# Start-up of a fused attention and mixture-of-experts kernel: order of the loads, of the gate matmuls, and who computes the low parts of x

**Profiler page.** One profiled execution on the slowest core, in us unless ns is written; L12 is line 12 of the kernel. 1 busy time (PEld: TensorE's weight loads), 2 busy tenths in 40 slices (PEclk: granted clock), 3 DMA queues, 4 the chain that ended last, 5 costly groups with the idle time before them and its releaser, 6 DMA issues.

```text
span 1981.7 us, 31517 instructions
## 1 busy us (share of the span) xinstructions
PE 1941.8 (98%) x10738; PEld 1748.6 (88%) x10738; DVE 1116.6 (56%) x1847; ACT 715.8 (36%) x1516; POOL 519.3 (26%) x596
## 2 busy tenths in 40 slices
PE   7889999999999999999999999999999989999999
PEld 6779999999988999998999889998999879988888
DVE  7666665554555545555555555455554576666665
ACT  5533222222332332222223222233233455555554
POOL 5332252222222222222222222222222342222220
PEclk9999999999999999999999999999999999999999
DMA  7110000000000000000000000000000000000002
GB/s 277 35 43 22 22 22 22 21 21 21 21 21 21 32 26 27 21 21 21 21 21 21 21 21 21 21 21 21 21 32 25 8 22 22 21 21 21 21 21 95
DMA packets 19865, 61.39 MB, mean 31 GB/s; under 512 B 2672, under 2 KB 2672, under 8 KB 19824
## 3 DMA queue, kind: packets, MB, share of 16 engines
q1 hardware_dynamic: 19824, 60.84, 9.0%
HBM read 56.12 MB, written 4.72 MB: 31 GB/s over the span
## 4 chain that ended last, share of the span: by engine, by line
PE 93%; DVE 2%; issue 1%; ACT 1%; POOL 1%; DMA 0%; SPq 0%; POOLq 0%; DVEq 0%; ACTq 0%
PE first_banks L504 37%; PE bank L504 6%; PE bank L521 5%; PE bank L522 5%; PE bank L534 5%; PE bank L526 5%; PE bank L535 5%; PE bank L536 5%; PE last_banks L534 3%; PE last_banks L535 3%; PE last_banks L536 3%; PE last_banks L522 3%; PE last_banks L521 3%; PE last_banks L526 3%; DVE x_sum L1085 1%
## 5 line engine op out<-in xcount | busy, mean ns | idle before, releaser
L504 PE MATMUL first_banks<-x_hi,w_hi 128*128 128x384 f32 x1440 | 487.8, 339 | 10.3 <-ACT h_raw L800 6.0
L504 PE MATMUL first_banks<-x_hi,w_lo 128*128 128x384 f32 x1440 | 485.0, 337 | 0.0
L504 PE MATMUL first_banks<-x_lo,w_hi 128*128 128x384 f32 x1440 | 483.9, 336 | 0.0
L800 ACT ACTIVATE h_raw<-first_banks 128x384 f32<-128x384 f32 x360 | 176.5, 490 | 730.1 <-PE first_banks L504 728.4
L1102 DVE TENSOR_TENSOR h_raw<-first_banks,h_raw 128x384 f32<-128x384 f32 x240 | 133.7, 557 | 375.7 <-PE first_banks L504 375.3
L331 POOL TENSOR_TENSOR w_sum<-raw 128x256 f32<-128x256 f32 x40 | 29.5, 739 | 1115.3 <-PE first_banks L504 1101.3
L1120 DVE SCALAR_TENSOR_TENSOR acc<-bank,route,acc 128x512 f32<-128x512 f32 x336 | 240.3, 751 | 125.8 <-PE bank L536 125.8
L504 PEld LDWEIGHTS first_banks<-x_hi,w_hi 128*128 128x128 f32 x1440 | 271.0, 188 | 20.3 <-ACT h_raw L800 6.5
L504 PEld LDWEIGHTS first_banks<-x_lo,w_hi 128*128 128x128 f32 x1440 | 271.1, 188 | 5.6
L504 PEld LDWEIGHTS first_banks<-x_hi,w_lo 128*128 128x128 f32 x1440 | 270.8, 188 | 0.0
L809 ACT ACTIVATE h_hi<-h_raw 128x384 fp32r<-128x384 f32 x288 | 151.2, 526 | 207.0 <-DVE h_raw L1102 207.0
(11 more groups left out here) (112 smaller groups left out, 2986.0 us busy)
## 6 DMA issues: line engine op xcount, KB each, us to landing
raw<-in_w_up SPq DMA_DIRECT2D x40, 512.0 KB, 3.2
raw<-in_w_down SPq DMA_DIRECT2D x40, 512.0 KB, 3.3
qk<-in_q_k SPq DMA_DIRECT2D x18, 512.0 KB, 4.7
v_rows<-in_v SPq DMA_DIRECT2D x18, 256.0 KB, 3.7
out<-acc SPq DMA_DIRECT2D x18, 256.0 KB, 2.0
gate_w<-in_w_gate SPq DMA_DIRECT2D x1, 16.0 KB, 5.0
```

The costliest lines, as they stand in the source:

```text
L504: mm = nc.tensor.matmul(up_ps[s], w[:, s, kk, :], xs[:, s, kk, :], start=first and s in (M1, M2, M5), stop=kk == 1 and w is w1_lo, skip_gr ...
L800: nc.scalar.activation(h_raw[:, to[0], to[1], :], src, ACT.Copy).then_inc(fork_done, 1)
```

**Timings so far.**

- time, median of 3: 1983.61 us (1982.02 to 1984.99)
- time of the profiled execution: 1983.61 us
- span of its profile: 1981.7 us
- TensorE (PE) busy: 1941.8 us, 98%
- VectorE (DVE) busy: 1116.6 us, 56%
- ScalarE (ACT) busy: 715.8 us, 36%
- GpSimd (POOL) busy: 519.3 us, 26%
- PE busy in 0 to 20 us / 20 to 40 / 40 to 60: 9.66 / 18.15 / 15.44 us
- PE busy in 60 to 80 us / 80 to 100 / 100 to 120: 18.75 / 19.20 / 12.99 us
- DVE busy in 40 to 60 us / 60 to 80 / 80 to 100: 19.10 / 19.68 / 5.38 us

**Task.**

```python
scores = scale * np.matmul(q_c, k_c.transpose(0, 1, 2, 4, 3))   # chunks of 64
scores = scores - np.max(scores, axis=-1, keepdims=True)
attn = np.exp(scores)
attn = attn / (np.sum(attn, axis=-1, keepdims=True) + 1e-09)
x = np.matmul(attn, v_c)                                        # -> (2304, 512)
logits = x @ w_gate
P = np.exp(logits - logits.max())
for _ in range(8):
    P /= P.sum(1, keepdims=True) + 1e-09
    P /= P.sum(0, keepdims=True) + 1e-09
    P *= N / E
for e in range(E):
    out += P[:, e:e + 1] * (np.maximum(x @ w1[e], 0.0) @ w2[e])
h = out @ w_in
y = np.where(h > 0.0, h, np.exp(np.minimum(h, 0.0)) - 1.0) @ w_out
```

**Change tried.** The loads of q/k and v of a tile are issued side by side, tile by tile, from the fifth tile on. The low parts M5, M6, M3 and M7 of the first two pairs move from VectorE to GpSimd. The gate matmuls of blocks 2 to 5, their turns, copies and logits move to later places, those of blocks 2 and 3 behind step 1, those of blocks 4 and 5 into step 2; the conversion of the second group's weights is split around the maximum over partitions, and the exponential of the routing is issued in step 3 in place of step 4.

```diff
--- before.py
+++ after.py
@@ -67,8 +67,8 @@
 
 SUM_ORDER = [[M5, M6, M3, M7]] * 3 + [[M5, M6, M7, M3]] * 3
 X_ORDER = [PRODUCTS["first"], PRODUCTS["first"], PRODUCTS["relu"]] + [[M1, M2, M4, M5, M7, M6, M3]] * 3
-LOWS_POOL = [[M1, M2, M4], [M1, M2, M4], [M1, M5, M2, M4]] + [[M1, M2, M4, M5, M7]] * 3
-LOWS_DVE = [[M5, M6, M3, M7], [M5, M6, M3, M7], [M6, M3, M7]] + [[M6, M3]] * 3
+LOWS_POOL = [PRODUCTS["first"], PRODUCTS["first"], [M1, M5, M2, M4]] + [[M1, M2, M4, M5, M7]] * 3
+LOWS_DVE = [[], [], [M6, M3, M7]] + [[M6, M3]] * 3
 BAL = 8
 FIRST_BALANCE = 4
 
@@ -288,11 +288,9 @@
             sp.dma_start(raw2[:, :, :], w_down[0, :, :, :]).then_inc(raw2_loaded, 16)
             load_v(2)
             load_v(3)
-            for i in range(TILES):
-                if i + DEPTH < TILES:
-                    load_qk(i + DEPTH)
-                if i >= DEPTH:
-                    load_v(i)
+            for i in range(DEPTH, TILES):
+                load_qk(i)
+                load_v(i)
                 if i == 8:
                     sp.dma_start(gate_w[:, :, :], w_gate.rearrange("(k p) e -> p k e", p=P)).then_inc(gate_loaded, 16)
             sp.wait_ge(gate_done, BLOCKS)
@@ -410,9 +408,13 @@
             x_low(0, M2)
             norm(8)
             norm(9)
+            x_low(0, M5)
             norm(10)
+            x_low(0, M6)
             norm(11)
+            x_low(0, M3)
             norm(12)
+            x_low(0, M7)
             norm(13)
             x_low(0, M4)
             x_low(1, M1)
@@ -423,21 +425,27 @@
             nc.gpsimd.memset(gate_wide[:, :, :].bitcast(F32), 0.0).then_inc(gate_zero, 1)
             pool.wait_ge(gate_loaded, 16)
             nc.gpsimd.tensor_tensor(gate_d[:, :, :], gate_w[:, 2:4, :], gate_w[:, 0:2, :], ALU.subtract).then_inc(gate_diff, 1)
+            x_low(1, M5)
             pool.wait_ge(gate_hi_done, 2)
             nc.gpsimd.tensor_tensor(gate_wide[:, 0:KT, EXPERTS:2 * EXPERTS], gate_w[:, :, :],
                                     gate_wide[:, 0:KT, 0:EXPERTS].bitcast(F32), ALU.subtract).then_inc(gate_lo_done, 1)
             nc.gpsimd.tensor_tensor(gate_wide[:, KT:6, EXPERTS:2 * EXPERTS], gate_d[:, :, :],
                                     gate_wide[:, KT:6, 0:EXPERTS].bitcast(F32), ALU.subtract).then_inc(gate_lo_done, 1)
+            x_low(1, M6)
             norm(15)
+            x_low(1, M3)
             norm(16)
+            x_low(1, M7)
             norm(17)
             x_low(1, M4)
             for s in LOWS_POOL[2]:
                 x_low(2, s)
 
-            convert(1, 2, "relu")
+            w1_sums(1, 2, "relu")
             pool.wait_ge(part_max_done, 1)
             nc.gpsimd.partition_all_reduce(all_max, part_max, P, bass.bass_isa.ReduceOp.max).then_inc(all_max_done, 1)
+            w1_lows(1)
+            w2_lows(1)
             for g in range(1, GPE):
                 convert(g + 1, PAIRS * g + 2, "relu")
             pool.wait_ge(balance, BAL * SINKHORN_STEPS + 1)
@@ -606,8 +614,9 @@
                     pe.wait_ge(soft_done, TILES)
                 if b in (2, 3):
                     pe.wait_ge(logits_done, b - 1)
+                    pe.wait_ge(acc_done, 8 + b)
                 if b in (4, 5):
-                    pe.wait_ge(acc_done, 6 + b)
+                    pe.wait_ge(logits_done, b - 1)
                     x_split(2, M5)
                     x_split(2, M4)
                     x_split(2, M2)
@@ -676,26 +685,25 @@
                         pe.wait_ge(const_ready, 2)
                         gate_of(0)
                         gate_of(1)
-                    if n == 1 and s == M7:
+                    if n == 1 and s == M4:
                         gate_turn(0)
                         gate_turn(1)
-                    if n == 1 and s == M4:
-                        gate_of(2)
-                        gate_of(3)
                 return after
 
             step(0, 0, 0, "first", x_new=0, rounds=ROUND_OF[0], ahead=round_begin(0), after=round_end(0))
-            def gates_1():
-                gate_turn(2)
-                gate_turn(3)
-                pe.wait_ge(logits_done, 4)
-
-            step(1, 0, 1, "first", x_new=1, rounds=ROUND_OF[1], ahead=round_begin(1), after=round_end(1), before_close=gates_1)
-            gate_of(4)
-            gate_of(5)
+            step(1, 0, 1, "first", x_new=1, rounds=ROUND_OF[1], ahead=round_begin(1), after=round_end(1),
+                 before_close=lambda: pe.wait_ge(logits_done, 2))
+            gate_of(2)
+            gate_of(3)
 
             def gates_2(s):
                 if s == M5:
+                    gate_turn(2)
+                    gate_turn(3)
+                if s == M7:
+                    gate_of(4)
+                    gate_of(5)
+                if s == M4:
                     gate_turn(4)
                     gate_turn(5)
 
@@ -964,24 +972,27 @@
             high(1, H22, "first")
             x_copy(17)
             high(1, H21, "first")
+            for s in X_ORDER[2]:
+                x_high(2, s)
             gate_copy(2)
             gate_copy(3)
-            for s in X_ORDER[2]:
-                x_high(2, s)
-            gate_copy(4)
-            gate_copy(5)
-
-
-            relu_step(2)
+
+
+            def gates_2(where):
+                if where == "high12":
+                    gate_copy(4)
+                    gate_copy(5)
+
+            relu_step(2, after=gates_2)
             convert(1, 2)
 
             def route_exp(where):
-                if where == "fork11":
+                if where == "fork12":
                     act.wait_ge(neg_max_done, 1)
                     nc.scalar.activation(route_flat, logits_flat, ACT.Exp, bias=neg_max).then_inc(balance, 1)
 
             for n in range(PAIRS, PAIRS * GPE):
-                relu_step(n, after=route_exp if n == FIRST_BALANCE else none)
+                relu_step(n, after=route_exp if n == PAIRS else none)
                 if n % PAIRS == 2:
                     convert(n // PAIRS + 1, n)
             with act.Fori(GPE, MOE_GROUPS - 1) as g:
@@ -1218,19 +1229,15 @@
             x_sums(0, (M5, M6))
             softmax_tail(8)
             softmax_head(10)
-            x_low(0, M5)
             softmax_tail(9)
             x_sums(0, (M3,))
             softmax_head(11)
-            x_low(0, M6)
             softmax_tail(10)
             x_sums(0, (M7,))
             softmax_head(12)
-            x_low(0, M3)
             softmax_tail(11)
             join(0, H11, up_c, M2, 1, "first")
             softmax_head(13)
-            x_low(0, M7)
             softmax_tail(12)
             low(0, H11, "first")
             softmax_head(14)
@@ -1249,29 +1256,23 @@
                 add_tile(0, 0, i, "first")
 
 
-            x_low(1, M5)
             x_sums(1, (M3,))
             softmax_head(15)
-            x_low(1, M6)
             x_sums(1, (M7,))
             softmax_head(16)
-            x_low(1, M3)
             softmax_tail(15)
             join(1, H11, up_c, M2, 1, "first")
             softmax_head(17)
-            x_low(1, M7)
             softmax_tail(16)
             low(1, H11, "first")
             softmax_tail(17)
             join(1, H12, up_b, M3, 3, "first")
             join(1, H22, up_a, M7, 2, "first")
             low(1, H12, "first")
+            low(1, H22, "first")
             logits_of(0)
             logits_of(1)
-            low(1, H22, "first")
             low(1, H21, "first")
-            logits_of(2)
-            logits_of(3)
             x_sums(2, (M5, M6))
             for i in range(TPB):
                 add_tile(1, 1, i, "first")
@@ -1285,19 +1286,22 @@
             def logits_2(where):
                 if where == "begin":
                     x_low(2, M7)
+                    logits_of(2)
+                    logits_of(3)
+                if where == "low21":
                     logits_of(4)
                     logits_of(5)
                     dve.wait_ge(logits_done, BLOCKS)
                     nc.vector.tensor_reduce(part_max, logits_flat, AX_X, ALU.max).then_inc(part_max_done, 1)
+                if where == "add5":
+                    dve.wait_ge(all_max_done, 1)
+                    nc.vector.tensor_scalar(neg_max, all_max, -1.0, None, ALU.mult).then_inc(neg_max_done, 1)
 
             relu_step(2, 2, "first", after=logits_2)
             for n in range(PAIRS, PAIRS * GPE):
                 it = n - FIRST_BALANCE
 
                 def balance_at(where, it=it):
-                    if it == -1 and where == "add5":
-                        dve.wait_ge(all_max_done, 1)
-                        nc.vector.tensor_scalar(neg_max, all_max, -1.0, None, ALU.mult).then_inc(neg_max_done, 1)
                     if 0 <= it < SINKHORN_STEPS:
                         if where == "begin":
                             scale_rows(it)
```

**Outcome.** Slower: a run takes 1.7% more time than it did.

The changed kernel takes 2017.3 us (2016.1 to 2021.3, four runs), the kernel before, on the same chips, 1984.3 us: ratio 1.0169 (interval 1.0148 to 1.0190), 33 us slower. The profiled execution took 2017.2 us, its span is 2015.3 us.

The account below looks back on a forecast made before the run. TensorE is busy without a gap after 130 us, so only the start-up, mostly its load order, can move the time. Loads add 24 us, low parts remove 3, gates 8: +13 us, 1997 us, range 1987 to 2006.

Parts of the forecast that it names:

- 24 us for the loads: Start-up: q/k loads exposed from sixth to tenth tile, five times 4.5 us is 22 us, plus 2 us in later rounds.
- 3 us gained by the low parts on GpSimd: Between 40 and 80 us: eight x_lo passes leave nearly full VectorE for GpSimd, worth 3 us at most.
- The way to the other side: Start-up: exposed loads land in 2 us each, load order costs only 10 us, about 1982 us; chance of faster 0.08.
- way upwards: Start-up: matmuls slow down between the loads, scores at 1.13 us as early on, giving 2004 us.
- likeliest case: Whole sum: 24 us added for loads, 3 and 8 us removed, +13 us, 1997 us; slower 0.84.
- The gates: Gates of blocks 2 to 5 fill TensorE's 5.7 us x_lo wait; with slow matmuls and two short waits, 8 us gained.

**Why the prediction was wrong.**

The forecast was 13 us slower, 1997 us, 1987 to 2006; measured were 33 us slower, 2017 us. The direction and the main mechanism were right. Of the sum's terms, 24 us for the loads was too small, 3 us gained by the low parts on GpSimd did not come, and the maximum over partitions was not in the sum at all.

**Main cause: the order of the loads, 32 us.** With this order alone in the kernel before, the time was 2016.7 us against 1984.6. The q/k load of a tile stands on the queue behind a v load that waits for the values of four tiles back, so it is issued only when TensorE is about to need it. The prediction said this, and put the shown load at 4.5 us per tile at five tiles, 22 us, and 2 us after that: 24 us. The waits were sized well: at the five tiles they were 3.9 to 5.2 us, 21.4 us together, and all waits for q/k rose from 10.2 to 35.1 us, 24.9 us. The way to the other side that the prediction named, loads that land in 2 us, did not come: they took 3.6 us. With the old load order put back into the changed kernel, it took 1988.4 us, 29 us less.

**The failed size: matmuls counted at their old speed.** The sum set a tile at 2.5 + 4.5 = 7 us; it took 8.1 us, of which 4.1 us were work. Scores, turn and values took 1.13, 1.11 and 1.97 us in place of 0.64 to 0.69, 0.66 and 1.08 to 1.15. The clock row gives 0.59 of full speed between 40 and 60 us, a mean of the levels 1.2 and 2.4 GHz. With the new load order alone TensorE was busy 11.9 us longer for the same matmuls (1953.7 against 1941.8 us): 6.8 us up to the tenth tile's scores, 5 us in the rounds behind. Slow matmuls were named as a possible way upwards, to 2004 us, and left out of the likeliest case, though the kernel before had shown 1.13 us for scores that came after a wait for a load. The Trainium skill, TensorE: Matmul & The Clock Gate, Part 1: The HAM clock gate, says that the array is throttled by default and activity releases it. The trace agrees: before, the scores took 1.13 us among the early waits and 0.64 us once the tiles followed each other without waits for loads. With the loads one tile further ahead the waits were 0.7 to 2.2 us, the scores took 0.69 us in the traced execution, and the same pairs of loads cost 6 to 7 us in place of 32.

**The missing term: 9 us for the maximum over partitions.** The change puts this reduction ahead of the low parts of the second group's weights. The prediction's sum has no term for it. The reduction has 0.38 us of recorded work, but GpSimd stood still 5.65 us before it and 6.96 us behind it, and TensorE waited 9.0 us for w_lo at the start of step 3. With the old place of the reduction the changed kernel took 2008.3 us, 9 us less; with the old load order too, the same edit was worth 9.5 us. The trace of the kernel before had 6.6 us of such standing still ahead of the reduction, off the path of anything. The Trainium skill, GPSIMD Engine Reference, section 2.1 Instruction dispatch, says that the first call to a freshly loaded kernel costs about 6 us that no instruction shows. The trace agrees for the 5.65 us ahead; behind it come 6.96 us more, before the ordinary subtraction. What GpSimd did in these 6.96 us no record shows.

**The gates: right.** Moving the gate matmuls to where TensorE had waited was put at 8 us. Alone in the kernel before they gave 9 us (1976.0 against 1985.2). The 5.7 us wait for x_lo fell to 0.3 us; two waits of 1.3 and 0.8 us for evictions and logits went, and the slow gate matmuls behind the wait.

**The low parts on GpSimd: wrong in sign, or nothing.** They were booked as 3 us gained, because VectorE was nearly full. Relieved, VectorE was busy 12.46 in place of 19.10 us between 40 and 60 us, and the kernel was not faster: 1978.9 us with them, 1976.0 us without, in otherwise equal kernels with the moved gates. TensorE's waits for x_lo were 6.9 us with and 3.0 us without. The intervals of the two times overlap, so a cost of about 3 us is not shown by them.

The parts add up: 32 + 9 - 9 + 3 = 35 us against 33 us measured together, or 32 us with the 29 us that the load order costs inside the changed kernel. Against the forecast, 8 us come from the load order, 9 us from the maximum, 3 to 6 us from the low parts, and the gates give 1 us more than booked. Not settled is how the waits and the slow matmuls share the 32 us: the profiled execution with this order alone has 23.6 us of idle time and 11.9 us of slower work, but it was 2 us slower than the median. Nor is it settled whether the low parts cost anything.

**What to carry to other kernels.**

A load on an in-order queue is as far ahead as the wait of the load before it lets it be, whatever the number of buffers; write down for each load which work must end before its issue, and count the tiles in between. When the forecast opens a wait of some microseconds at every tile, price the work between the waits at the speed that the trace shows after such waits, not at the speed of the stretch without them. Move this reduction over partitions only where GpSimd has some 13 us to spare on both sides together, since its recorded time of 0.38 us says nothing of what it holds up.

**What the runs showed of the hardware.**

- The reduction over partitions: 5.65 us before it and 6.96 us after it on GpSimd, with 0.38 us recorded; with the old load order 5.71 and 7.22 us. Two configuration instructions of 11 ns each stand on GpSimd's queue at 150.1 and 150.2 us:

```profile
L446 POOLq MODIFY_POOL_CONFIG  x2: 11/11/11, 150.1 to 150.2; - x2
L446 POOL PARTITION_ALL_REDUCE small<-small x1: 377/377/377, 155.8 to 155.8; - x1
```

- With waits of 4.0 us between 4.1 us of work the matmuls stayed slow for four tiles on end. Shorter waits went either way: scores behind waits of 0.7 to 2.2 us took 0.69 us with the loads one tile further ahead, but 1.14 us behind a wait of 1.95 us with the new load order alone. The length of the wait before a matmul alone did not tell its speed.
- Until 20 us the slice of the profile gives a granted clock of 1.00, while 32 scores matmuls took 1.13 us there and 0.64 us from 23 us on: the durations told of the slow stretch, the clock row did not. The changed kernel's row gives 0.79 from 20 to 40 us and 0.59 from 40 to 60 us, while every scores matmul group there took 1.13 us.
